# The second series of gathers waits for the third last instead of the second last

### What does this kernel compute?

```python
top2 = np.argpartition(-noisy_logits, 2, axis=1)[:, :2]
...
for e in range(E):
    for k in range(2):
        mask = top2[:, k] == e
        ...
        h = np.maximum(x[mask] @ w1[e], 0.0)
        out[mask] += top2_w[mask, k, None] * (h @ w2[e])
```

### What does the change do?

In series kk = 0 nothing changes (a gather waits for the second last). In series kk = 1 a gather waits for the third last, so three are under way instead of two.

```diff
                 for i in range(TT):
-                    if i >= 2:
-                        pool.wait_ge(gathered[kk][i - 2], 16)
+                    if i >= 2 + kk:
+                        pool.wait_ge(gathered[kk][i - 2 - kk], 16)
                     pool.indirect_dma_start(
                         out=rows[:, i, :], out_offset=None, in_=sorted_y[:, :],
                         in_offset=bass.IndirectOffsetOnAxis(ap=ordered[kk][:, i:i + 1], axis=0),
```

### What did one profiled run look like?

How to read it: one execution, slowest core, us unless ns; L and a number is a source line. 1 busy time by engine, 2 the same in 40 slices (tenths; PEclk the granted TensorE clock), 3 DMA queues, 4 the chain that set the end, 5 groups by cost and what they waited for, 6 DMA issues and landing times.

```text
span 787.1 us, 13024 instructions
## 1 busy us (share of the span) xinstructions
PE 762.4 (97%) x4116; PEld 643.1 (82%) x4117; DVE 298.5 (38%) x821; ACT 225.9 (29%) x527; POOL 455.4 (58%) x264
## 2 busy tenths in 40 slices
PE   7999999999999999999999999999999999999992
PEld 6777898898989999998877888888888888888871
DVE  4777543235323523444563222322223322222233
ACT  5999522223223223322312111111112111112110
POOL 6888995000200300069599395798939898945533
PEclk8999999999999999999899999999999999999996
DMA  8642492000200100053631531616152525216137
GB/s 287 230 136 92 140 364 90 1 1 4 78 1 0 75 5 0 0 188 119 228 120 54 176 117 40 255 52 253 40 215 78 211 95 218 75 43 184 54 100 261
DMA packets 37275, 92.06 MB, mean 117 GB/s; under 512 B 5760, under 2 KB 5888, under 8 KB 37248
## 3 DMA queue, kind: packets, MB, share of 16 engines
q1 hardware_dynamic: 22416, 45.83, 17.1%
q0 software_dynamic: 10368, 37.75, 13.5%
q10 hardware_dynamic: 4464, 8.13, 2.8%
HBM read 67.06 MB, written 24.64 MB: 117 GB/s over the span
## 4 chain that ended last, share of the span: by engine, by line
PE 84%; POOL 7%; DMA 5%; issue 1%; ACT 1%; DVE 1%; POOLq 0%; ACTq 0%; DVEq 0%
PE bank L1465 18%; PE bank L1379 17%; PE bank L1329 17%; PE bank L1493 17%; PE bank L1282 4%; DMA gathered_b<-sorted_y,arena 3%; PE bank L1273 3%; POOL ring L621 3%; POOL ring L619 3%; PE bank L1255 2%; PE bank L1474 2%; DMA ring_raw<-in_moe_w 2%; PE bank L1395 1%; PE bank L1454 1%; PE bank L1389 1%
## 5 line engine op out<-in xcount | busy, mean ns | idle before, releaser
L1493 PE MATMUL bank<-ring,hidT_hi 128*128 (+1 forms) x496 | 158.4, 400 | 2.2 <-DVE hidT_lo L1114 2.2
L621 POOL TENSOR_TENSOR ring<-ring_raw,ring 128x2048 fp32r<-128x2048 f32 x32 | 147.9, 4623 | 2.5
L667 POOL DMA_INDIRECT sorted_x<-y_rows,arena x24 | 25.2, 1051 | 207.8 <-DVEq L1049 201.7
L1465 PE MATMUL bank<-ring,xsT_hi 128*128 (+1 forms) x496 | 137.9, 400 | 1.8 <-DVE xsT_lo L1096 1.5
L619 POOL TENSOR_TENSOR ring<-ring_raw,ones 128x2048 fp32r<-128x2048 f32 x32 | 115.8, 3619 | 21.9 <-DMA ring_raw<-in_moe_w 21.8
L1379 PE MATMUL bank<-w_out_sb,gated_hi 128*128 128x512 f32 x384 | 121.1, 397 | 0.0
L1493 PEld LDWEIGHTS bank<-ring,hidT_hi 128*128 128x128 f32 x496 | 90.8, 188 | 22.5 <-issue 2.7
L1465 PEld LDWEIGHTS bank<-ring,xsT_hi 128*128 128x128 f32 x496 | 92.3, 191 | 20.4 <-issue 2.5
L1493 PE MATMUL bank<-ring,hidT_lo 128*128 (+1 forms) x248 | 97.9, 395 | 0.0
L1329 PE MATMUL bank<-xT_hi,w_in_hi 128*128 (+1 forms) x256 | 86.7, 339 | 0.0
L1329 PE MATMUL bank<-xT_lo,w_in_hi 128*128 (+1 forms) x256 | 86.0, 336 | 0.0
(11 more groups left out here) (184 smaller groups left out, 1098.1 us busy)
## 6 DMA issues: line engine op xcount, KB each, us to landing
ring_raw<-in_moe_w POOLq DMA_DIRECT2D x24, 1024.0 KB, 9.4
ring_raw<-in_moe_w SPq DMA_DIRECT2D x8, 1024.0 KB, 6.5
xs<-sorted_x SPq DMA_DIRECT2D x31, 256.0 KB, 2.7
sorted_y<-ys ACTq DMA_DIRECT2D x31, 256.0 KB, 2.0
sorted_y<-zeros SPq DMA_DIRECT2D x1, 4864.0 KB, 25.1
arena<-in_k SPq DMA_DIRECT2D x8, 520.0 KB, 4.4
w_in_raw<-in_moe_w_in SPq DMA_DIRECT2D x2, 2048.0 KB, 9.7
arena<-in_q SPq DMA_DIRECT2D x8, 384.0 KB, 3.6
```

Of the source, the lines that this page charges most:

```text
L621: ins = pool.tensor_tensor(lo, raw, hi.bitcast(F32), ALU.subtract)
L667: pool.indirect_dma_start(out=sorted_x[:, :], out_offset=bass.IndirectOffsetOnAxis(ap=row_at[k][:, kk:kk + 1], axis=0), in_=y_rows_all[:, ...
L1465: last = pe.matmul(bank[1 + half][:, :], x[:, c * P:(c + 1) * P], ring[:, bass.ds(at * 2 * WE + (w + c * FE + half * BANK), BANK)], start= ...
L1493: last = pe.matmul(bank[5][:, :], x[:, c * P:(c + 1) * P], ring[:, bass.ds(at * 2 * WE + (w + CH * FE + c * DM), DM)], start=c == 0 and n ...
```

### What were the times without the change?

| | us |
|---|---|
| median of 3 runs | 784.88 (784.77 to 785.32) |
| the profiled execution, its own time | 788.7 |
| the profiled execution, its span | 787.1 |
| TensorE busy | 762.4 (97% of the span) |
| GpSimd busy | 455.4 (58%) |
| VectorE busy | 298.5 (38%) |
| gathers of series 1, first and last start | 755.4 and 779.7 |
| gathers of series 0, first and last start | 706.2 and 726.8 |
| last store of a tile to sorted_y, issued | 772.06 |

### Did it help?

The edit hardly moved the run time (-0.45%).

Over 17 runs each, the kernel took 782.89 us (lowest 780.55, highest 784.78) after the change and 786.61 us (784.62 to 788.05) before it. The ratio is 0.9955, 95% interval 0.9943 to 0.9967: 3.5 us less, with 2.6 to 4.5 us as the interval (0.0045, 0.0057 and 0.0033 times 786.61). The change makes the kernel faster, by less than the 5.5 us forecast.

The account below looks back on a forecast made before the run. The second series of gathers, with its sums and stores, sets the end: from 766, 4.4 MB take 11.1 us, plus 3 us ragged ending, span about 780.5 to 781.5. Time: 784.9 less 5.5, 779.4 us, range 776.8 to 783.2.

Parts of the forecast that it names:

- Main cause: Second series of twelve gathers: waiting for every second gather costs 1.8 us a gather, against GpSimd's own 1.28 us.
- the wait nearly vanishes and the series runs at GpSimd's pace: Second series, three under way: landing of 3.35 us is under three steps (3.84 us); last gather starts about 770, not 779.75.
- about four gathers fewer (1 MB) are left to move: Transfers from 766 us on: 4.4 MB left instead of 5.42 MB, 11.1 us at 395 GB/s, to 777.
- the ragged ending: End of the span: 3 us added after the full-rate transfers as the queue drains.
- The limit shared by all transfers: From 766 us on, transfers share one limit, 340 to 410 GB/s in the full slices before the change.
- VectorE's bound: Sums of the second series: VectorE free at 765.77, 0.68 us each, no end before 773.9; with last store 776.4 at least.
- The way to the other side: Second series: three gathers before a longer store backlog stretch each other, landings reach 6 us, time 787 us; no separate chance.

### Why was the prediction right in direction and too large in size?

The kernel got faster by the cause named, and by less than said: 5.5 us were forecast, 3.5 us (2.6 to 4.5) were measured. In the traces, from the first gather of the second series to the end of the span, it was 31.7 us before and 27.3 us after (26.6 in a second profile); the forecast came to 25.1 to 26.1.

**Main cause: shown.** With a third gather under way, GpSimd no longer stands idle before every second gather: its waits for a gather's landing fell from 11.8 us (ten of them) to 3.8 us (three). The twelfth starts 17.3 us after the first instead of 24.35 and lands at 24.1 instead of 28.45, and the last sum and store follow it. That this comes from the gathers' overlap and needs no store of the output beside them was shown by holding all those stores back until the last sum: going from two under way to three still brought the last landing from 24.7 to 21.6 us and the time from 792.16 to 787.34 us, of which 3.2 us lie behind the first gather in the traces. In the real kernel the same overlap shows as filled holes: behind the first store of the output nearly the same bytes (5.34 and 5.08 MB) move at 314 GB/s instead of 260.

**The prediction held that the wait nearly vanishes and the series runs at GpSimd's pace: half right, the first step that failed.** It held for the first five gathers (1.26 to 1.30 us apart). It rested on a landing of 3.35 us, read with at most two under way, against three steps of 3.84 us. With three, and with the stores of the output beside them, landings of 5.7 and 6.85 us stand in the chain that ends last, and GpSimd waited 3.8 us in all (1.13, 1.02, 1.68). The last gather started at 17.3 us, not at the 14.6 us forecast. The stores cost the gathers part of this: with all stores of the output held back the last gather landed at 21.6 us instead of 24.1 (23.4 in the second profile). They are not the whole reason: without them landings of 5.07, 4.91 and 4.63 us remained, and the last start was at 16.9. A landing counts when the last of the transfer engines that share the gather has reported: in the trace after the change the sixteen reports of the eleventh gather are spread from 20.63 to 22.60 us after the first gather's start, and VectorE's sum of it begins at 22.62. The Trainium skill says the same in "DMA: Bandwidth & Descriptors", section "Why a DMA increments its semaphore by 16 and not by 1": up to 16 engines finish independently, and only the full count means landed. The traces agree.

**The prediction held that 10.6 us after the first gather about four gathers fewer (1 MB) are left to move: the step that failed most.** Measured was 5.16 MB left instead of 5.42, one gather's worth less. The step also contradicted its own pace: by then six gathers had started before the change, and at 1.26 us apart no more than nine could have; eight had. The terms of the sum were 10.6 us, 4.4 MB at 395 GB/s (11.1 us) and 3 us for the ragged ending, together 24.7 us; the span stated from them was 0.4 to 1.4 us longer. With 5.16 MB at the same rate the middle term is 13.1 us, and the sum 26.7 us, against 27.3 and 26.6 measured. This term alone makes up for 2.0 us.

**The limit shared by all transfers: seen, but not shown to bind alone.** The kernel after moves 357 to 416 GB/s for 8.8 us on end, of the 16.7 us that follow 10.6 us after the first gather. The Trainium skill, "DMA: Bandwidth & Descriptors", section "Where 436 GB/s comes from", puts the ceiling of the ports to SBUF that these engines share at 435 GB/s; the fullest slices here reach 421 and 429, below it. Issuing still earlier brought nothing: with four gathers under way the last landed at 20.3 us, with no waits at 18.3 us, instead of 24.1 (23.4 in the second profile), and the stretch was 27.6 us both times. That isn't proof of the limit, for the first store came late there (13.3 and 16.3 us after the first gather instead of 11.2), since ScalarE and VectorE had stood still. The bytes speak for it: at 11.2 us four under way had moved only 0.16 MB more than three, 0.4 us at 400 GB/s (an estimate). An estimate of what three under way come to follows from the rows: 11.2 us to the first store, 5.08 MB at 400 GB/s (12.7 us), and some 3 us from the last sum's start to the end, 26.9 us. The two profiles stand at 27.3 and 26.6. The forecast's 25.1 to 26.1 lay under it.

**VectorE's bound (free for the sums at 10.4 us, 8.2 us of work, so no end before 18.6 us): right, and not reached.** Its last sum ended at 24.9. Seven sums, not the eight forecast, followed one another before it had to wait.

**The way to the other side (stretched landings eat the gain): real in part.** Landings did stretch, to 7.0 us at most, but the last still came 4.3 us earlier.

**What stays open.** Moving three sums ahead of the last tile's copy, so that stores began 7 us earlier, brought nothing (ratio 0.9953); a third gather that took 5.69 us to land delayed the series. Whether the early stores did that, or chance, a single trace doesn't tell. Why ScalarE and VectorE stand still with four and more gathers under way is open too, and with it what four would bring if they didn't.

### What carries over to other kernels?

A wait that allows n transfers under way costs something as long as n issues take less time than one landing. But a landing read with n under way may not hold with n+1: here it was 3.35 us at the start with two, and up to 7.0 us with three and the stores beside them. Before pricing the gain of earlier issue, count the bytes that are still to move when the next stage opens, and divide by the rate of the full slices. In these runs more depth than three moved the waiting from one queue to another. Compare traces from the first instruction that the change can touch, not from zero; here 3.4 of 7.8 us lay ahead of it, nearly all of them the clock's.

### What did the runs show of the hardware beyond that?

**An unbroken row of gathers on GpSimd went with other engines standing still.** With twelve issued 1.26 us apart, ScalarE idled 3.66 us ("remote") and VectorE 3.56 us ("issue") in the middle of the last tile, and went on 0.4 us and 1.0 us after the last gather's start; with four under way ScalarE idled 0.86 us and VectorE twice (1.67 and 0.75 us). With two or three under way VectorE idled at most 0.4 us there. What they waited for, the traces don't show.

**A sum with two inputs in SBUF holds up the writing of a gather's descriptors.** In the kernel after, the gather at 767.60 took GpSimd 1.34 us instead of 0.95, while VectorE's sum ran from 767.37 to 768.12. Ten gathers of the second series in the eight traces began 0.23 us into a sum, and all took 1.34 to 1.35 us. Those that began 0.54 or 0.55 us into one took 1.02 to 1.03. In all 23 cases in which a sum had begun at least 0.09 us before the gather and had more than 0.13 us to go, the gather ended 0.83 or 0.84 us after that sum's end. A subtraction of VectorE with one input in PSUM ran likewise, from 0.15 us before to 0.54 us after the start of this gather (second profile of the kernel after), and cost it nothing:

```profile
764.34 0.95 POOL L715 DMA_INDIRECT gathered_b<-sorted_y,arena  x1 [0.30 <-issue]
```

The Trainium skill, "SBUF — State Buffer", section "Who interferes with whom", says that a VectorE instruction with two SBUF inputs contends with a GpSimd instruction that reads SBUF, through the read interface that they share. The traces agree, up to 0.5 us a gather (1.48 instead of 0.95 at 768.51 before the change).

**One packet of instructions rides on the same engines.** In each trace, 4 to 5.4 us after the first gather, the instruction queue moved one packet of 16,384 bytes. In the two of these six traces in which it took longest, the third gather landed latest. The last column counts how many of the sixteen reports of that landing are in the trace:

```
kernel                         packet us   third gather, start to last report us   reports
four under way                    0.88        3.30        4
three under way, again            0.88        3.77        5
three under way                   0.89        3.75        5
no waits                          1.17        3.35        5
three sums moved ahead            1.34        5.69        9
three under way, outputs held     1.69        5.07        7
```

That the packet delays the one engine on which it rides, and with it the landing, is argued from these few and not shown. In the trace with three sums moved ahead, the first stores of the output ran beside it too.
